# Attention, routed experts and MLP on one core: the second batch's gates moved behind the experts, identity transposes in TensorE's gaps

### Which function is being tuned?

```python
def _moe_ref(x, expert_emb, tau, w1, w2):          # x: 1536 tokens x 512, 8 experts, 1024 hidden
    xn = x / (np.linalg.norm(x, axis=-1, keepdims=True) + 1e-06)
    en = expert_emb / (np.linalg.norm(expert_emb, axis=-1, keepdims=True) + 1e-06)
    logits = xn @ en.T / tau
    expert_idx = np.argmax(logits, axis=1)
    probs = np.exp(logits - logits.max(-1, keepdims=True))
    probs /= probs.sum(-1, keepdims=True) + 1e-09
    gate_w = probs[np.arange(N), expert_idx]
    for e in range(E):
        mask = expert_idx == e
        ...
        h = np.maximum(x[mask] @ w1[e], 0.0)
        out[mask] = gate_w[mask, None] * (h @ w2[e])

def _moe2_ref(x, w_in, w_out):                     # 512 -> 2048 -> 512
    h = x @ w_in
    return np.maximum(0.01 * h, h) @ w_out
```

### What was edited?

`gate_exp(1)` on ScalarE and `inverse_norms(1)`, `gates(1)` on VectorE go from ahead of the expert loop to behind it; in their place ScalarE waits for `ss_done`. `keep_busy` transposes the identity matrix into a PSUM bank that nobody reads then; it is called at eight places of TensorE's order. The wait for the last piece of w2 is taken at the product that reads it, and two of the last weight chunks of ScalarE go ahead of the eviction of `y`.

```diff
--- before.py
+++ after.py
@@ -651,7 +651,7 @@
             act.drain().then_inc(yev_done, 1)
             act.wait_ge(xtr_done, 1)
             act.activation(xT_hi[:, :, :], xT_ps[:, :].rearrange("p (c t) -> p c t", c=CD), ACT.Copy).then_inc(xhi_done, 1)
-            gate_exp(1)
+            act.wait_ge(ss_done, 2)
             with act.Fori(0, E, 2) as e0:
                 for par in range(2):
                     e = e0 + par
@@ -689,13 +689,14 @@
                         act.wait_ge(htr_done, k * 2 + 2 + AHEAD)
                         act.activation(hT_hi[:, 4:8, :], hT_ps[1][:, :].rearrange("p (c t) -> p c t", c=4),
                                        ACT.Copy).then_inc(hhi_done, 1)
-                        next_weights(range(6, 12))
+                        next_weights(range(6, 14))
                         act.wait_ge(y_done, k + 1 + AHEAD)
                         act.wait_ge(y_stored, k * 16 + DMA_AHEAD)
                         act.activation(y_sb[:, :], y_ps[:, :], ACT.Copy).then_inc(yev_done, 1)
-                        next_weights(range(12, 16))
-
-
+                        next_weights(range(14, 16))
+
+
+            gate_exp(1)
             total = act.value_load(itab[0:1, 2 * E:2 * E + 1], min_val=E, max_val=MAXB)
             act.wait_ge(y_done, total + AHEAD)
             act.wait_ge(y_stored, total * 16 + DMA_AHEAD)
@@ -838,11 +839,9 @@
                 pe.matmul(ps.rearrange("p (i e) -> p i e", e=E), ones[:, :],
                           seen_b[:, :].unsqueeze(1).to_broadcast([P, QT + 1, E]), start=True, stop=False)
 
-            def listed(tiles, first_, last_, placed_before=None):
+            def listed(tiles, first_, last_):
 
                 for i in range(tiles.start, tiles.stop):
-                    if placed_before is not None:
-                        pe.wait_ge(placed_done, placed_before + i - tiles.start + 1)
                     mm = pe.matmul(list_ps, in_place[:, i, :], in_row[:, i, :],
                                    start=(first_ and i == tiles.start), stop=(last_ and i == tiles.stop - 1))
                 return mm
@@ -858,8 +857,14 @@
                 pe.wait_ge(placed_done, 2 * QT)
                 listed(ALL, True, True).then_inc(rows_done, 1)
 
+            def keep_busy(records, ps):
+
+                for _ in range(records):
+                    pe.transpose(ps[:, 0:P], ident[:, :], ident[:, :])
+
             def second_batch():
 
+                keep_busy(6, pT_ps[0])
                 pe.wait_ge(oh_done, 2)
                 ranks_seen(rank_ps)
                 ranks(rank_ps, EARLY, True).then_inc(rank_done, 1)
@@ -867,10 +872,17 @@
                 for j in range(EARLY.stop):
                     pe.matmul(late_ps.rearrange("p (i e) -> p i e", e=E)[:, EARLY.stop:, :], ones[:, :],
                               onehot_b[:, j:j + 1, :].to_broadcast([P, QT + 1 - EARLY.stop, E]), start=False, stop=False)
+                keep_busy(22, pT_ps[0])
                 pe.wait_ge(oh_done, 3)
                 ranks(late_ps, LATE, True).then_inc(rank_done, 1)
-                listed(EARLY, True, False, 2 * QT + EARLY.stop)
-                listed(LATE, False, True, 2 * QT + QT + EARLY.stop).then_inc(rows_done, 1)
+                keep_busy(8, pT_ps[0])
+                for i in range(QT):
+                    if i > 0:
+                        keep_busy(4 if i == LATE.start else 2, pT_ps[0])
+                    pe.wait_ge(placed_done, 2 * QT + EARLY.stop + i + 1 + (LATE.stop - LATE.start) * (i >= LATE.start))
+                    mm = pe.matmul(list_ps, in_place[:, i, :], in_row[:, i, :], start=(i == 0), stop=(i == QT - 1))
+                mm.then_inc(rows_done, 1)
+                keep_busy(38, pT_ps[0])
 
             def banded_path():
                 for h in range(2):
@@ -966,6 +978,7 @@
                 return pe.matmul(ps, lhs_lo, rhs_hi, start=False, stop=last_)
 
             x_transposed(0)
+            keep_busy(12, pT_ps[0])
             with pe.Fori(0, E, 2) as e0:
                 for par in range(2):
                     e = e0 + par
@@ -1000,9 +1013,9 @@
                         hidden(1, range(CD // 2, CD)).then_inc(h_done, 1)
                         x_transposed(k + 1)
                         pe.wait_ge(yev_done, k + 1)
-                        for piece in (2, 3):
-                            pe.wait_ge(split_done[piece], e * 4 + AHEAD)
                         for f in range(CF):
+                            if f % 4 == 0:
+                                pe.wait_ge(split_done[2 + f // 4], e * 4 + AHEAD)
                             if f == 1:
                                 pe.wait_ge(relu_done, k * 2 + 2 + AHEAD)
                                 h_transposed(1)
@@ -1047,6 +1060,7 @@
                         mm.then_inc(out_done, 1)
                 mm.then_inc(o_done, 1)
 
+            keep_busy(64, bank[6])
             total = pe.value_load(itab[0:1, 2 * E:2 * E + 1], min_val=E, max_val=MAXB)
             pe.wait_ge(yev_done, total + 1)
             pe.wait_ge(xlo_done, total + 1)
@@ -1505,8 +1519,6 @@
             for g in (GROUPS - 2, GROUPS - 1):
                 squares(xc[:, g % XR, :, :], g % 3, HP - 1)
             square_sums()
-            inverse_norms(1)
-            gates(1)
             with dve.Fori(0, E, 2) as e0:
                 for par in range(2):
                     e = e0 + par
@@ -1529,6 +1541,8 @@
                         next_weights(range(6, 16))
 
 
+            inverse_norms(1)
+            gates(1)
             total = dve.value_load(itab[0:1, 2 * E:2 * E + 1], min_val=E, max_val=MAXB)
             dve.wait_ge(gathered, total * 16 + 32)
 
```

### What does the profiler show before the change?

One profiled execution on the slowest core, in us unless ns is written; L12 is line 12 of the kernel. 1 busy time (PEld: TensorE's weight loads), 2 busy tenths in 40 slices (PEclk: granted clock), 3 DMA queues, 4 the chain that ended last, 5 costly groups with the idle time before them and its releaser, 6 DMA issues.

```text
span 667.9 us, 10585 instructions
## 1 busy us (share of the span) xinstructions
PE 613.3 (92%) x3094; PEld 492.1 (74%) x3095; DVE 305.7 (46%) x842; ACT 287.2 (43%) x591; POOL 94.2 (14%) x201
## 2 busy tenths in 40 slices
PE   1999978993789999998999959999999999999997
PEld 1877756763578888777887747888878888788886
DVE  3566677675474145638427534333342222422222
ACT  1566656760574255748436533333332222422222
POOL 4011121220222222323222200000000000000000
PEclk9999999995799999999999969999999999999999
DMA  6166555532286117549618372000030000100001
GB/s 249 57 221 213 197 182 204 176 98 91 83 286 229 47 53 277 193 141 329 248 47 281 111 250 82 0 1 0 1 126 0 0 0 0 63 0 0 0 0 63
DMA packets 38114, 76.78 MB, mean 115 GB/s; under 512 B 2936, under 2 KB 15224, under 8 KB 37568
## 3 DMA queue, kind: packets, MB, share of 16 engines
q1 hardware_dynamic: 34992, 66.32, 28.7%
q0 software_dynamic: 2800, 9.18, 4.0%
q10 hardware_dynamic: 288, 0.88, 0.4%
HBM read 65.36 MB, written 11.01 MB: 114 GB/s over the span
## 4 chain that ended last, share of the span: by engine, by line
PE 51%; issue 25%; POOLq 8%; DVE 6%; DMA 5%; POOL 1%; DVEq 1%; ACT 1%; SPq 1%; ACTq 0%
PE bank L964 13%; PE bank L965 13%; PE bank L966 13%; PE bank L773 3%; DMA v_flat<-in_v 3%; PE bank L786 2%; POOLq L526 2%; PE bank L754 2%; PE bank L814 2%; PE bank L813 2%; POOLq L514 2%; DMA tau_f<-in_tau 1%; POOLq L517 1%; DVE p_sb L1154 1%; POOLq L523 1%
## 5 line engine op out<-in xcount | busy, mean ns | idle before, releaser
L1550 DVE TENSOR_TENSOR g_sb<-g_sb,bank 128x512 f32<-128x512 f32 x48 | 33.0, 687 | 139.9 <-ACT g_sb L718 139.9
L718 ACT ACTIVATE g_sb<-bank 128x512 f32<-128x512 f32 x48 | 28.7, 598 | 145.9 <-PE bank L966 145.8
L964 PE MATMUL bank<-yT_hi,hiA 128*128 128x512 f32 x192 | 76.1, 396 | 0.0
L964 PE MATMUL bank<-hiB,gT_hi 128*128 128x512 f32 x192 | 75.3, 392 | 0.5 <-DVE gT_lo L1552 0.2
L965 PE MATMUL bank<-yT_lo,hiA 128*128 128x512 f32 x192 | 75.2, 392 | 0.0
L966 PE MATMUL bank<-yT_hi,loA 128*128 128x512 f32 x192 | 75.2, 392 | 0.0
L966 PE MATMUL bank<-hiB,gT_lo 128*128 128x512 f32 x192 | 74.8, 389 | 0.0
L965 PE MATMUL bank<-loB,gT_hi 128*128 128x512 f32 x192 | 74.7, 389 | 0.0
L1488 DVE TENSOR_TENSOR loB<-raw,hiB 128x512 fp32r<-128x512 f32 x80 | 51.1, 685 | 27.9 <-ACT hiB L648 27.9
L1488 DVE TENSOR_TENSOR loA<-raw,hiA 128x512 fp32r<-128x512 f32 x64 | 40.0, 684 | 22.5 <-ACT hiA L648 22.5
L1154 DVE CUSTOM_DVE_ANT_0 p_sb<-bank,mask 128x288 f32<-128x288 f32 (+1 forms) x96 | 37.5, 427 | 27.5 <-PE bank L773 24.0
(11 more groups left out here) (209 smaller groups left out, 1191.2 us busy)
## 6 DMA issues: line engine op xcount, KB each, us to landing
raw<-in_w SPq DMA_DIRECT2D x32, 1024.0 KB, 5.9
v_flat<-in_v SPq DMA_DIRECT2D x8, 584.0 KB, 8.1
raw<-in_w_in SPq DMA_DIRECT2D x4, 1024.0 KB, 5.5
raw<-in_w_out SPq DMA_DIRECT2D x4, 1024.0 KB, 8.7
vT_sb<-in_vT SPq DMA_DIRECT2D x8, 448.0 KB, 6.7
k_sb<-in_kT SPq DMA_DIRECT2D x7, 480.0 KB, 4.2
x_tokens<-xc SPq DMA_DIRECT2D x24, 128.0 KB, 2.4
y_in<-y_tokens SPq DMA_DIRECT2D x12, 256.0 KB, 4.5
```

The lines of the kernel that those rows point to most:

```text
L964: pe.matmul(ps, lhs_hi, rhs_hi, start=first_, stop=False)
L1550: dve.tensor_tensor(g_sb[f % 2][:, :], g_sb[f % 2][:, :], g_ps[f % 2][:, :], ALU.max).then_inc(leaky_done, 1)
```

### How fast was the old version?

| what | value |
|---|---|
| median time of 3 runs | 665.16 us |
| the profiled execution's own time | 669.64 us |
| its span, on which all of its rows lie | 667.9 us |
| its mean granted TensorE clock | 0.972 |
| PE busy | 613.3 us, 92% of the span |
| DVE busy | 305.7 us, 46% |
| ACT busy | 287.2 us, 43% |
| POOL busy | 94.2 us, 14% |

### What did the forecast say?

The prediction took TensorE to bound the experts and the MLP; its terms, 1.1 (routing) + 5.1 (output product) + 1.4 (products behind it) + 1.7 (MLP entry), summed to 9.3 us, giving 655.9 us, between 652.8 and 659.6.

### What happened to the run time?

Change in run time: -1.0%.

The changed kernel takes 658.47 us (median of 4 runs, 657.43 to 659.48) where the kernel before takes 665.27 us (4 runs, 664.86 to 665.42). The ratio is 0.9899, interval 0.9881 to 0.9916: 6.8 us faster. The profiled execution took 658.86 us, with a span of 657.2 us and a mean granted clock of 0.995 (before 669.64, 667.9 and 0.972).

The account below looks back on a forecast made before the run.

Parts of the forecast that it names:

- First block, 5.1 us for the output product: First expert's block: with the gates gone, the wait for the relu shrinks and the output product starts 5.1 us earlier.
- 1.4 us for a held clock: Products behind the first expert's output product: held at the high clock instead of the low one, they return about 1.4 us.
- Routing, 1.1 us: Second batch's routing: identity transposes hold the clock, so last list products and first token block's transposes each halve, 1.1 us.
- MLP entry, 1.7 us: Entry of the MLP: transposes and products at the low clock halve, partly given back to the input splits, 1.7 us.
- The step that the moved gates fit into the wait there: Entry of the MLP: the moved gates fit into the wait for the scatter and the reload; no size of its own.

### Why the prediction came out right in its range, and where its steps failed

The prediction gave 655.9 us with a range of 652.8 to 659.6; measured are 658.47, a gain of 6.8 us where 9.3 were forecast. Direction and range held, but two of the four terms gave nothing or less, and a part of the change that earned something was left out.

**The main cause is the move of the gates.** With this move alone, no transposes and the old chunk order, the kernel took 661.11 us where the kernel before took 665.90 (ratio 0.9918), about 5 of the 6.8 us. With the gates put back ahead of the experts and all else as changed, half of the gain was gone (0.9950 instead of 0.9899). In the traces the first relu (ScalarE's step behind the first hidden product, for which TensorE waits) starts 8.13 us after the first block's `xT_hi` (ScalarE's copy of the transposed tokens) instead of 11.11, in every kernel with the gates moved. The first block ends 10.19 us after the relu instead of 12.0 to 13.0, in the changed kernel and with the gates alone. Of this, 1.2 us are VectorE's, which has its own gate operations out of the way and reaches the low half of the hidden layer earlier; the rest, 0.7 to 1.7 us, is the clock, which stayed at 2.4 GHz behind the shorter wait. That last part is not certain: in two further traces of kernels with the same first block as the changed one the clock fell behind that wait all the same, and the block ended 10.76 and 11.00 us after the relu. With the gates put back the clock was high again by the output product, and the first block, from `xT_hi` to its end, was 4.16 us longer than in the changed kernel: the relu's part and VectorE's. No run moved the gates on one of the two engines alone.

**First block, 5.1 us for the output product: too large.** From `xT_hi` the first output product moved up by 4.2 us (16.07 to 11.91). The prediction took 3 us of earlier release for ScalarE and 1.7 us of exponentials, 4.7 us for the relu, and TensorE's wait for it was to shrink from 3.75 to about one us; the relu gained 3.0, and the wait is 2.73. Left out was that ScalarE, once VectorE's sum of squares is done, needs 1.8 us more before its first chunk of weights (the sum ends at 168.05, the chunk starts at 169.84), which is what the 4.7 lacks. The other 1.2 us of the 4.2 are VectorE's. Its timeline before and after the change, at the first chunks and the low half (`hT_lo`):

```profile
176.58 2.50 DVE L1488 TENSOR_TENSOR loB<-raw,hiB 128x512 fp32r<-128x512 f32 x4 [1.74 <-ACT hiB L648]
...
179.00 0.68 DVE L1497 TENSOR_TENSOR hT_lo<-bank,hT_hi 128x512 fp32r<-128x512 f32 x1
```

```profile
170.50 0.69 DVE L1502 TENSOR_TENSOR loB<-raw,hiB 128x512 fp32r<-128x512 f32 x1 [2.46 <-ACT hiB L648]
...
173.31 0.69 DVE L1511 TENSOR_TENSOR hT_lo<-bank,hT_hi 128x512 fp32r<-128x512 f32 x1
```

The first chunk starts 0.13 us behind the relu (170.37) instead of 1.71 (174.87), as the gates' operations no longer stand ahead of VectorE's loop, and the low half 2.94 us behind it instead of 4.13. The output product follows the low half by 0.8 us in both. All in all ScalarE idles 7.00 us behind `xT_hi` in every kernel with the gates moved; by its program it waits for VectorE there, but no run made that wait shorter.

**Behind it, 1.4 us for a held clock: near in size, wrong in cause.** The output product to the end of the first block fell from 8.08 us to 6.41, or from 7.08 in the second trace of the kernel before. But with no identity transposes at all it is 6.41 us too, so they are not what held the clock. They may even endanger it: with them TensorE finishes its first products earlier and waits 2.7 us for the same relu, and the clock fell behind that wait in two traces of four; in the two traces without any, and in the one with 20 instead of 38 ahead of the gathered block, the wait is 1.26 to 1.50 us and the clock held.

**Routing, 1.1 us: failed.** From the first rank product to `xT_hi` it is 14.99 us where it was 14.46 and 14.69. The list's products brought 0.28 us (from the first rank product to the list of tokens, 8.27 instead of 8.55) and the first block's transposes about 0.5, not 1.1 together, and 38 identity transposes behind the list gave it back: TensorE needs 1.8 to 2.05 us after the last of them before it can start on the gathered block, in every kernel that has 38, and in the changed kernel that ended 1.42 us after the gather had landed. Before, that stretch lay within TensorE's wait for the gather. With 20 of them the block's transposes started with the landing, 0.9 us earlier. The Trainium skill, page "Runtime: NRT & Kernel Launch", section "Instruction fetch mechanics", says that a taken branch to instructions not yet loaded makes the engine wait for a fetch; TensorE does leave a branch at this place, but no run here shows the fetch.

**MLP entry, 1.7 us: failed.** The last eviction of y to the end takes 285.20 us, where it took 284.03 and 284.29 before. The clock fell anyway, some 2.7 us behind the last of the 64 transposes, after TensorE had waited 1.73 us for its input; without the 64 transposes the kernel measured 0.9887, no slower than the changed one's 0.9899. One trace, with the chunk order back, kept the clock there and took 281.94 us, about 2 us less than the traces with the same order in which it fell: the term was not too large, it just wasn't earned in the profiled execution. The late input told below is what made the stretch longer. A fall is not certain either. The four timed executions of the changed kernel have mean granted clocks of 0.995, 0.997, 0.992 and 1.000, so in the last one, which was not traced, the clock must have held there too, and it took 658.08 us, only 0.4 under the median. The step that the moved gates fit into the wait there held: with only the gates moved the stretch is 283.87 us.

**Not in the prediction: the chunk order.** Two of the last weight chunks now precede ScalarE's eviction of y, so VectorE enters the next expert without a backlog. The wait for the low half of the hidden layer falls from 2.04 to 0.48 us in the second block and from 1.74 to 0.48 us in the other expert of one block. From the first to the last eviction of y this brings 3.0 us against the second trace of before, and 4.5 us against the first, in which the clock fell behind the longer wait. With this order alone put back, the stretch is 195.87 us instead of 191.44, and there too the clock fell.

**And about 1 us of that is given back.** The reload ahead of the MLP lands 8.59 us after the last eviction of y begins; with only the chunk order put back it is 7.61, as in the traces of before (7.63 and 7.56). In the six traces with the new order it lies between 8.25 and 9.61 us, and the last eviction to the end takes 284.00 to 285.74 us; with the old order and a fallen clock the latter takes 283.87 to 284.29. What differs is where VectorE's last chunks fall while GpSimd prepares the scatter. Timeline of GpSimd and VectorE after the change, and with only the gates moved:

```profile
371.86 2.59 DVE L1502 TENSOR_TENSOR loA<-raw,hiA 128x512 fp32r<-128x512 f32 x4
...
372.68 0.52 POOL L529 TENSOR_TENSOR carry<-zero_i 128x1 int32<-128x1 int32 x1 [1.30 <-ACT y_sb L695]
...
374.02 1.31 POOL L509 DMA_INDIRECT y_tokens<-y_sb,dcopy  x1 [0.82 <-issue]
```

```profile
376.11 0.19 POOL L529 TENSOR_TENSOR carry<-zero_i 128x1 int32<-128x1 int32 x1 [1.31 <-ACT y_sb L695]
...
376.58 2.50 DVE L1501 TENSOR_TENSOR loA<-raw,hiA 128x512 fp32r<-128x512 f32 x4 [1.22 <-ACT hiA L648]
...
377.12 1.04 POOL L509 DMA_INDIRECT y_tokens<-y_sb,dcopy  x1 [0.82 <-issue]
```

The small operation takes 0.52 us instead of 0.19 and the scatter's issue 1.31 instead of 1.04; that is 0.6 of the 1.0 us, and the rest is not traced to a cause. After the change the small operation starts amid VectorE's chunks, and with only the gates moved it falls into a pause of theirs. By the Trainium skill, page "SBUF — State Buffer", section "SBUF: two separate sides", a VectorE operation with two SBUF inputs and a GpSimd operation that reads SBUF exclude each other at a shared port. The split is such a VectorE operation, and the rows of the small operation agree. Those of the issue don't: with only the gates moved VectorE's chunks cover all of it (376.58 to 379.08), and it takes 1.04 us. No run took the chunks away there, so the cause of both stays open.

The sum against the second trace of before: 3.0 (relu) + 1.85 (first block behind it: 1.2 VectorE, 0.67 clock) + 3.0 (chunk order) - 0.3 (routing) - 0.9 (MLP) = 6.6 us. The gates' 4.85 of it are shown by the run with the gates alone, which has the same stretch from `xT_hi` to the end of the first block as the whole change, 18.32 us; in the two traces in which the clock fell it is 18.89 and 19.13. The timed worth of the chunk order (1.7 us between two kernels without transposes, whose traces differ by 1.2 from `xT_hi` to the end) is not clear of the noise, and why the clock falls at the MLP's entry stays open.

### What carries over to other kernels?

Work that nothing reads yet belongs behind what the bounding engine waits for, even on engines that are more than half idle: the norms and six small exponentials of the gates were worth some 5 us here. Before you pay TensorE to stay at its high clock, ask what it waits for next: here the relu waited for VectorE and ScalarE, and without any filler the time was the same within the noise (0.9891 against 0.9899). Filler that makes TensorE reach such a wait earlier makes the wait longer. Filler work has to end well before the awaited data lands, since the engine may need time between the filler and the work behind it (1.8 to 2.05 us here); 38 transposes were too many and 20 were not. Where the order of an engine off the critical path is changed, look at what the next block's first user of that engine waits for, and at who shares its time at the end of the loop.

### What did the runs show of the hardware?

The same gap can drop the clock or not: behind 2.04 us of idle time TensorE's clock fell to 0.71 of full speed (mean over 195 to 200 us) in one execution of the kernel before, and behind 2.09 us it stayed at 1.00 in another. Behind the wait for the first relu it was the same: it fell behind 2.69 us in two traces and held behind 2.68 and 2.73 us in two others, of kernels with the same first block. The Trainium skill, page "TensorE: Matmul & The Clock Gate", section "What's actually happening", says the same of a kernel's start, that how many products run slow differs from run to run. So one trace of a kernel can be some 2 us off another one by the clock alone, as here.

A densely busy TensorE did not carry its clock into the work behind it: 7.15 us of back-to-back identity transposes were followed by 1.73 us of idle time, and the transposes and products from 382 to 388 us then ran at 1.2 GHz (0.50 in the windows from 384 us).
